# Who starts the stores of the split weights: SyncE between its loads, or GpSimd from its own queue

### What is the reference?

```python
B, H, S, D = 4, 8, 768, 64                 # attention: chunk 32, context 16 left and 8 right, 8 memory keys
attn_out = ...                             # softmax(q_c k_full^T / 8) v_full for each chunk
x = attn_out.transpose(0, 2, 1, 3).reshape(B * S, H * D)      # 3072 x 512

def layer(x, w_in, w_out):                 # w_in 512 x 2048, w_out 2048 x 512
    h = x @ w_in
    g = h - tanh(h)                        # second layer: max(h, 0) + alpha * min(h, 0)
    return g @ w_out

out = layer2(layer1(x))
```

### Which lines change?

The 64 stores leave SyncE's queue. GpSimd begins each from its own DMA queue, in its loop over the `y` units: at unit n's place it waits until VectorE has split unit n and then begins its store. At the same place before, GpSimd had already gone through its own low parts up to 8 units ahead. The semaphores waited for and signalled are the same, and so is what is stored.

```diff
--- before.py
+++ after.py
@@ -616,14 +616,6 @@
                     else:
                         src = w[j, :, QUARTER[i], :]
                     sp.dma_start(wraw[:, n % WR, LO, :], src).then_inc(w_in[n % WR], 16)
-                if n >= 8 and low_by(n - 8) == DVE_LOW:
-                    store_low(n - 8)
-
-            def store_low(n):
-                _, b, p, i = UNIT_AT[n]
-                sp.wait_ge(v_lo, HIGH_DVE[n])
-                sp.dma_start(parts_scr[b // NB, p, PARTS_AT[i], :, :, :], wr[:, n % WR, :, :].bitcast(F32))\
-                    .then_inc(lo_stored[n % WR], 16)
 
             def load_x(b):
 
@@ -1094,6 +1086,12 @@
                     pool.tensor_tensor(wr[:, n % WR, LO, :], wraw[:, n % WR, LO, :], wr[:, n % WR, HI, :].bitcast(F32),
                                        ALU.subtract).then_inc(w_lo, 1)
 
+            def store_low(n):
+                _, b, p, i = UNIT_AT[n]
+                pool.wait_ge(v_lo, HIGH_DVE[n])
+                pool.dma_start(parts_scr[b // NB, p, PARTS_AT[i], :, :, :], wr[:, n % WR, :, :].bitcast(F32))\
+                    .then_inc(lo_stored[n % WR], 16)
+
             pool.memset(ident[:, :], 0.0).then_inc(ident_ready, 1)
@@ -1123,6 +1121,8 @@
                         if MADE["y", b, p, i] + 8 > n:
                             weights_low(n, MADE["y", b, p, i] + 8)
                             n = MADE["y", b, p, i] + 8
+                        if low_by(MADE["y", b, p, i] - 1) == DVE_LOW:
+                            store_low(MADE["y", b, p, i] - 1)
                         if i == 1 and p >= 2 or i == 2:
                             k = 7 * PB - 4 + PB * Y_ORDER.index(i) + p
                             for v in windows_due(b, k, DIV_LAG):
```

### Where does the old version spend its time?

How to read it: one execution, slowest core, us unless ns; L and a number is a source line. 1 busy time by engine, 2 the same in 40 slices (tenths; PEclk the granted TensorE clock), 3 DMA queues, 4 the chain that set the end, 5 groups by cost and what they waited for, 6 DMA issues and landing times.

```text
span 1069.6 us, 18019 instructions
## 1 busy us (share of the span) xinstructions
PE 1019.1 (95%) x5760; PEld 822.7 (77%) x5760; DVE 852.1 (80%) x1294; ACT 665.3 (62%) x1244; POOL 482.8 (45%) x550
## 2 busy tenths in 40 slices
PE   5789999798999999999999999999999999999998
PEld 4666777566767778888888888788888888888886
DVE  6588887797688879758889589989588799588783
ACT  5666665393656556466665577776577665677442
POOL 5459885008768700268700678402655102455000
PEclk9899999999999999999999999999999999999999
DMA  9958887985967879456696564695633775434673
GB/s 321 317 159 250 256 263 229 325 304 178 290 199 235 265 228 301 137 186 194 192 336 187 158 199 136 199 366 169 201 95 99 247 229 148 156 96 117 196 210 102
DMA packets 163211, 226.65 MB, mean 212 GB/s; under 512 B 15664, under 2 KB 101680, under 8 KB 163120
## 3 DMA queue, kind: packets, MB, share of 16 engines
q1 hardware_dynamic: 163120, 225.51, 66.9%
HBM read 169.88 MB, written 54.53 MB: 210 GB/s over the span
## 4 chain that ended last, share of the span: by engine, by line
PE 75%; DVE 7%; ACT 5%; issue 4%; POOL 3%; DMA 1%; ACTq 0%; SPq 0%; DVEq 0%
PE ps L838 24%; PE ps L839 23%; PE ps L840 23%; POOL wr L1094 3%; PE ps L820 2%; DVE s L1530 1%; PE ps L795 1%; PE ps L808 1%; ACT hl L1290 1%; ACT wr L1216 1%; DVE s L1512 1%; DMA wraw<-w_scr 1%; DVE hl L1585 1%; DVE wprob L1460 1%; DVE nmax L1467 0%
## 5 line engine op out<-in xcount | busy, mean ns | idle before, releaser
L1094 POOL TENSOR_TENSOR wr<-wraw,wr 128x256 fp32r<-128x256 f32 x376 | 337.6, 925 | 464.2 <-ACT wr L1216 463.2
L838 PE MATMUL ps<-xs,wr 128*128 128x512 f32 x672 | 270.2, 402 | 10.1 <-DVE xs L1038 3.0
L1585 DVE TENSOR_TENSOR hl<-s,hl 128x512 fp32r<-128x512 f32 x336 | 234.3, 712 | 50.3 <-ACT hl L1290 49.6
L1290 ACT CAST hl<-s 128x512 fp32r<-128x512 f32 x336 | 204.6, 619 | 111.1 <-PE ps L840 109.4
L838 PE MATMUL ps<-hl,wr 128*128 128x512 f32 x672 | 265.7, 395 | 8.3 <-ACT yst L1304 4.4
L840 PE MATMUL ps<-xs,wr 128*128 128x512 f32 x672 | 263.1, 391 | 0.0
L839 PE MATMUL ps<-xs,wr 128*128 128x512 f32 x672 | 263.1, 391 | 0.0
L839 PE MATMUL ps<-hl,wr 128*128 128x512 f32 x672 | 262.9, 391 | 0.0
L840 PE MATMUL ps<-hl,wr 128*128 128x512 f32 x672 | 262.7, 391 | 0.0
L1216 ACT CAST wr<-wraw 128x512 fp32r<-128x512 f32 (+1 forms) x238 | 137.1, 593 | 42.5 <-DMA wraw<-w_scr 25.7
L838 PEld LDWEIGHTS ps<-xs,wr 128*128 128x128 f32 x672 | 126.9, 189 | 43.4 <-issue 8.1
(11 more groups left out here) (73 smaller groups left out, 1095.4 us busy)
## 6 DMA issues: line engine op xcount, KB each, us to landing
wr<-parts_scr SPq DMA_DIRECT2D x224, 256.0 KB, 3.1
wraw<-in_w SPq DMA_DIRECT2D x224, 128.0 KB, 2.4
wraw<-w_scr SPq DMA_DIRECT2D x224, 128.0 KB, 2.4
quarter<-in_w SPq DMA_DIRECT2D x32, 512.0 KB, 5.1
parts_scr<-wr SPq DMA_DIRECT2D x64, 256.0 KB, 3.4
w_scr<-quarter SPq DMA_DIRECT2D x24, 512.0 KB, 4.3
wqk<-in_qk SPq DMA_DIRECT2D x32, 320.0 KB, 3.2
wv<-in_v SPq DMA_DIRECT2D x32, 192.0 KB, 3.6
```

The lines of the kernel that those rows point to most:

```text
L838: pe.matmul(ps, w_hi, x_hi_, start=first, stop=False, skip_group_check=True)
L1094: pool.tensor_tensor(wr[:, n % WR, LO, :], wraw[:, n % WR, LO, :], wr[:, n % WR, HI, :].bitcast(F32), ALU.subtract).then_inc(w_lo, 1)
L1290: act.copy(hl[:, m % HR, HI, :], src[:, :]).then_inc(g_hi, 1)
L1585: dve.tensor_tensor(hl[:, m % HR, LO, :], src[:, :], hl[:, m % HR, HI, :].bitcast(F32), ALU.subtract).then_inc(g_lo, 1)
```

### What were the times without the change?

| what | before |
|---|---|
| median of 3 runs | 1067.68 us |
| the profiled execution: its time, its span | 1071.43 us, 1069.6 us |
| busy: TensorE, VectorE, ScalarE, GpSimd | 95%, 80%, 62%, 45% of the span |
| stores `parts_scr<-wr` | 64, of 256 KB, all on SyncE's queue, 172.5 to 757.8 us |
| one such store: on SyncE's queue, issue to landing | 0.452 us median, 3.4 us median |
| GpSimd's low part, line 1094, 128x256 | 376 times, 0.742 us median, 15.387 us the longest |
| VectorE's low part of two units, line 1505, 128x512 | 0.68 us |

### What was predicted before the run?

Beside TensorE, late weight loads and VectorE were taken to bound block 0's y half. The sum was 1067.7 - 5 (SyncE's queue) + 20 (block 0) + 3 (block 3) = about 1085 us; forecast 1084 us, range 1060 to 1110.

### Faster or slower?

Change in run time: +1.9%.

The changed kernel took 1089.22 us, the median of four runs (1088.13 to 1093.57), against 1068.28 us before (four runs, 1066.29 to 1068.93). That is 20.9 us slower. The ratio on record is 1.0189, with a 95% interval of 1.0166 to 1.0213; it isn't the plain quotient of the two medians (1.0196), and the same holds for the ratios further down. The profiled execution after took 1088.13 us with a span of 1086.3 us, so the two traces differ by 16.7 us of span, and these are what the traces can account for.

A forecast was written before the change was run, and what follows sets the result against it.

The forecast's parts named there:

- SyncE's relief: y half of block 0: 64 store issues and waits for VectorE leave SyncE's queue, giving back an estimated 3 to 7 us.
- GpSimd's making of a store's descriptors is held back like its low part: Stores on GpSimd's queue: VectorE keeps GpSimd off the memory, so making their descriptors is delayed too; no separate size given.
- Stores land only in VectorE's pauses; five gaps of some 4 us in block 0: Block 0: slots come free late, loads start late and VectorE is starved, five gaps of some 4 us, +20 in the sum.
- 2 to 6 us at the end of block 3, where GpSimd's low parts queue behind the stores: End of block 3: GpSimd's low parts wait behind the stores, costing 2 to 6 us, +3 in the sum.
- The strongest case for the other side: GpSimd's queue isn't held, its idle time pays for stores, SyncE's loads come early: about 1061 us; faster by over 0.2%: 0.24.

### Why was the prediction right about the time and wrong about half of its reasons?

**The outcome.** 1084 us was forecast, with a range of 1060 to 1110 us, and slower as the likeliest case (0.68); 1089.22 us was measured, 1.89% slower by the ratio on record. The direction and the size were right: 16 us forecast (1084 against 1067.7), 20.9 measured. The reason that was to give the slowdown was not the one that gave it, so the near size is luck in part: the sum had -5 us for SyncE's relief, +20 for block 0 and +3 for block 3, where nothing could be measured for the first and the traces show 10.2 us for the second, 3.4 us for the third and 2.8 us of lower clock around the pauses of both. Two misses cancelled each other. (The sum itself gives 1085.7 us; the forecast was put at 1084.)

**The main cause.** 20 of the 64 stores stand in GpSimd's program behind a low part of its own (a subtraction for the next block's weights). VectorE's unbroken run of subtractions with both inputs in SBUF stretched it from 0.742 us, the median, to 14.86 us in block 0 and 14.23 us in block 3. The stores behind it begin up to 17 us late (the first at 253.88 us, against 236.79 us with the low parts made later), the slots come free late, SyncE begins no weight load for 15.6 us, and TensorE loses 10.2 us in block 0 and 3.4 us in block 3. In block 0, 4.6 us of TensorE's waits are for an input of the attention, which the same queue of SyncE loads (0.6 us before). With those 20 stores put back on SyncE's queue and the other 44 left on GpSimd's, the kernel took 1071.91 us against 1069.72 us of the kernel before (ratio 1.0015, interval 0.9995 to 1.0034): no loss can be measured. With only those 20 on GpSimd's queue it took 1087.09 us (ratio 1.0171). With all 64 there but GpSimd's low parts made 2 units ahead in place of 8, it took 1073.1 us (ratio 1.0029).

**GpSimd's making of a store's descriptors is held back like its low part.** This step failed. From 214 to 240 us VectorE was busy for 25.78 of 26 us, and in that stretch every store took GpSimd 0.542 us to begin and landed in 2.3 to 3.8 us (median 3.2); from SyncE's queue before, they took 2.0 to 4.4 us (median 3.4) in the same stretch. With GpSimd's low parts made later, six stores went out from 236.8 to 243.2 us, in the very run of subtractions that then held a low part for 11.11 us, at 0.54 us each and 2.5 to 3.9 us to landing. What VectorE holds is GpSimd's computing instruction; a store waits only if it stands behind one. The Trainium skill, page "SBUF — State Buffer", section "SBUF: two separate sides", says that an operation of VectorE with two SBUF inputs and a GpSimd operation that reads SBUF exclude each other for their whole length. The 14.86 us, ended 0.58 us after VectorE's last such subtraction, agree with the exclusion, though here it lasted over some twenty instructions and not one. The same section warns that the descriptors of a DMA from GpSimd are kept back while VectorE runs in a two-port performance mode; these traces show no such delay under two-input fp32 subtractions, and no run here has that mode on trial.

**Stores land only in VectorE's pauses; five gaps of some 4 us in block 0.** Neither the size nor the shape was right: 20 us were forecast, and TensorE lost 10.2 us there and a part of the 2.8 us at the lower clock. The trouble began with one stall near the end of the block and was no series through it: up to 240 us TensorE's busy time was as before (20.06 and 24.27 us against 20.47 and 24.22).

**2 to 6 us at the end of block 3, where GpSimd's low parts queue behind the stores.** 3.4 us were lost there, but the other way round: the stores queue behind a low part.

**SyncE's relief gives back 3 to 7 us.** It gives back nothing that can be measured: with 44 stores off its queue and the 20 late ones left on it the ratio was 1.0015 (0.9995 to 1.0034), so at most 0.5 us of gain. That is net of what the 44 stores may cost on GpSimd's queue, which was not measured apart. By the traces the queue was not the limit of the late loads from 187 to 214 us: the DMA engines were busy for the whole of it before and after (share 1.02 and 1.00), and in the next 26 us VectorE was (25.93 and 25.78 us). The freed queue only waited longer for TensorE (34.8 us in place of 21.2, from 160 to 300 us). That the loads there were limited by the DMA engines is read from the traces and was not tried by itself.

**What made the low part long** was tried: with VectorE's input subtractions replaced by copies on ScalarE (the low part of `x` left out in blocks 1 and 4), GpSimd's first low part took 1.02 us, and the change cost 8.5 us (1073.11 against 1064.61) in place of 20.9. So some 12 us of the loss went with VectorE's hold. In the other 8.5 us the order still acts, by the trace: the same low part waits 7.96 us for ScalarE, and stores whose tiles are ready wait behind it. But some 4 us of that wait come from the copies that the test itself put on ScalarE (4.15 us of waiting without them), so how much the order costs without the hold stays open.

**The strongest case for the other side** (GpSimd's queue not held, about 1061 us) was half true: its queue was not held, and the kernel still did not become faster.

### What carries over to other kernels?

An engine's queue of transfers is, as these traces show it, an in-order part of its program: before a transfer that frees a buffer is put on an engine, look at what stands in front of it there, at its longest duration and at what that instruction itself waits for, and not at the engine's idle share (in the kernel before GpSimd was busy for 0.54 of the 53 us from 187 to 240 us). A low part made 8 units ahead, and so inside VectorE's run, cost TensorE a wait of 2.7 us in block 0 of the kernel before, and much more with stores behind it; with all stores left where they were, making it 2 units ahead won back some 17 of 21 us. The same look is due on the other queue: a wait for a late store holds up every transfer behind it there, and 4.6 us of TensorE's waits in block 0 were for a load that has nothing to do with the weights. And a queue that waits for the consumer is no bottleneck: taking 44 stores off it gave nothing that could be measured here, where the loads were late while the DMA engines were busy throughout.

### What was not expected of the hardware?

- Stores begun by GpSimd (`software_dynamic` on the page) cost it 0.542 us each and landed in a median of 3.2 us (SyncE's before: 3.4) with VectorE busy for 25.78 of 26 us; one GpSimd subtraction in the same kind of stretch took 14.86 us.
- The hold lasts over a whole run of separate VectorE instructions: with a start at 239.07, 239.46 or 243.76 us the low part ended at 253.9 to 254.9 us each time, some 0.6 us after the last of VectorE's subtractions with both inputs in SBUF. It takes no pause of VectorE to end it: in two of the three cases, the kernel before among them, VectorE went straight on with additions that take one input from PSUM (2.47 us from 254.18 us in the kernel before), and the low part ended meanwhile. Within the run each VectorE instruction begins some 0.08 us before the one ahead ends (238.76 us and 0.68 us long, the next at 239.36); whether that is what keeps GpSimd out was not tried.
- The kernel before itself gets faster without that hold: with VectorE's seven input subtractions out of each of the two stretches (a kernel that leaves out the low part of `x` in two blocks) it took 1064.61 us against 1070.26 us (ratio 0.9954, 0.9934 to 0.9975). Whether the shorter low part or VectorE's lighter load gives the gain was not separated.
